# Relu's rows in two buffers, y scaled on ScalarE, the tokens' weights gathered a tile sooner

## The edit

`h_act` gets a second buffer (in the place of constants that are no longer read), and Relu and the store take it by the tile's parity. On SyncE, the fetch of tile t-1 is issued at the head of tile t's turn, before tile t's store and behind the weight loads of the turn before; until now tile t was fetched within its own turn, after its store and one piece of w1. `y_scale` moves from VectorE's turn, where it followed `h_lo` and `x_lo`, to the head of ScalarE's turn. GpSimd gathers the tokens' weights for tile t-5 ahead of the x gather of tile t (before: t-6, last), and scatters tile t-7 (before: t-8). 23 instead of 18 warming matmuls stand ahead of the first tile, and some pieces of the first expert's weights are split one step earlier.

```diff
--- before.py
+++ after.py
@@ -97,7 +97,7 @@
     X0BANK = (0, 5, 6, 7)
 
 
-    WARM, WARM_FIRST, WARM_CODES, WARM_TILES = 8, 4, 12, 18
+    WARM, WARM_FIRST, WARM_CODES, WARM_TILES = 8, 4, 12, 23
     SKIP = 4096
 
     ctx = ExitStack()
@@ -118,11 +118,15 @@
 
 
         ident = sb("ident", [128, 128])
-        warm = sb("warm", [128, 512], BF16)
-        ident_b = sb("ident_b", [QP, QP], BF16)
-        mask = sb("mask", [QP, NT, WIN], BF16)
-        rep = sb("rep", [PC, HALF, 128])
-        rep_r = sb("rep_r", [PC, HALF, 128], F32R)
+
+        with nc.sbuf_tensor("warm", [128, 512], BF16) as warm:
+            with nc.sbuf_tensor("ident_b", [QP, QP], BF16) as ident_b:
+                with nc.sbuf_tensor("mask", [QP, NT, WIN], BF16) as mask:
+                    with nc.sbuf_tensor("rep", [PC, HALF, 128], F32) as rep:
+                        with nc.sbuf_tensor("rep_r", [PC, HALF, 128], F32R) as rep_r:
+                            pass
+        h_act1 = sb("h_act1", [128, F])
+        rest_act = sb("rest_act", [128, 224])
         before = sb("before", [QP, QP])
         ones = sb("ones", [QP, QP])
         codes = sb("codes", [QP, E])
@@ -270,7 +274,7 @@
         x_parts = x_rows.rearrange("n (a c) -> (n a) c", a=QUADS)
         xg = tile_bufs[:, 0:2 * D].rearrange("p (a d) -> p a d", a=2)
         y_out = tile_bufs[:, 2 * D:4 * D].rearrange("p (a d) -> p a d", a=2)
-        h_act = tile_bufs[:, 4 * D:4 * D + F]
+        h_act = [tile_bufs[:, 4 * D:4 * D + F], h_act1]
 
 
         xg_t = [sb("xg_t0", [128, 2, KD * 128], F32R), xg_t1]
@@ -502,10 +506,12 @@
                         sp.sem_inc(s_in[par], 16 * PIECES)
 
             def h_store(t, par):
+
+                wait(sp, s_hp, 16 * QUADS * (t - 1))
                 for n in range(2):
                     wait(sp, s_relu, 2 * t + n + 1)
                     sp.dma_start(h_rows[par, :, n * 512:(n + 1) * 512],
-                                 h_act[:, n * 512:(n + 1) * 512]).then_inc(s_hw[n], 16)
+                                 h_act[par][:, n * 512:(n + 1) * 512]).then_inc(s_hw[n], 16)
 
             def h_back(t, par):
                 wait(sp, s_ht, 2 * t)
@@ -526,6 +532,7 @@
 
             def tile(t, par, w1=True, w2=True):
 
+                h_back(t - 1, 1 - par)
                 h_store(t, par)
                 if t == 1:
                     sp.wait_ge(s_weight_t, 1)
@@ -533,16 +540,13 @@
                         sp.dma_start(w_rows.rearrange("(n s p) o -> s n (p o)", s=2, p=QS)[s],
                                      weight_t[:, 64 * s:64 * s + QS]).then_inc(s_wrow, 16)
                 if w1:
+
                     e, at = next_of(t + 1)
-                    load_next(load_w1, s_w1_in, 1 - par, e, at, 0, 1)
-                h_back(t, par)
-                if w1:
-                    load_next(load_w1, s_w1_in, 1 - par, e, at, 1, PIECES)
+                    load_next(load_w1, s_w1_in, 1 - par, e, at, 0, PIECES)
                 if w2:
                     second(t, par)
 
             h_store(0, 0)
-            h_back(0, 0)
             sp.wait_ge(s_tabs, 2)
             e, at = next_of(1)
             load_next(load_w1, s_w1_in, 1, e, at, 0, PIECES)
@@ -555,6 +559,7 @@
                     with sp.If(used > t):
                         tile(t, t % 2, w1=(t < MT - 1))
                 with sp.If(used == t):
+                    h_back(t - 1, (t - 1) % 2)
                     second(t, t % 2)
 
 
@@ -763,11 +768,11 @@
                                         bounds_check=NTOK - 1, oob_is_err=False).then_inc(s_whole[t], 16)
 
             def step_of(t):
+                if t >= 5:
+                    gather_w(t - 5)
                 gather(t)
-                if t >= 8:
-                    scatter(t - 8)
-                if t >= 6:
-                    gather_w(t - 6)
+                if t >= 7:
+                    scatter(t - 7)
 
             for t in range(2, SURE + 2):
                 step_of(t)
@@ -780,7 +785,7 @@
                 with pool.If(used == t):
 
                     last = min(t + 1, MT - 1)
-                    for i in range(last - 7, t):
+                    for i in range(last - 6, t):
                         scatter(i)
                         if i + 2 < t:
                             gather_w(i + 2)
@@ -891,8 +896,8 @@
                                rows_of(bank[XBANK[k]])).then_inc(s_xt_hi, 1)
                 if k == 1:
                     first_hi(3)
-                elif k in (5, 9, 13, 17):
-                    first_hi((k - 1) // 4 + 3)
+                elif k in (4, 8, 12, 16):
+                    first_hi(k // 4 + 3)
             act.wait_ge(s_cent, 1)
             nc.scalar.activation(expo[:].rearrange("p t e -> p (t e)"), e_buf[:].rearrange("p t e -> p (t e)"),
                                  ACT.Exp).then_inc(s_expl, 1)
@@ -931,8 +936,8 @@
                 for n in range(2):
                     cols = slice(n * 512, (n + 1) * 512)
 
-                    wait(act, s_hw[n], 16 * t)
-                    nc.scalar.activation(h_act[:, cols].rearrange("p (a c j) -> p a c j", a=2, j=32),
+                    wait(act, s_hw[n], 16 * (t - 1))
+                    nc.scalar.activation(h_act[par][:, cols].rearrange("p (a c j) -> p a c j", a=2, j=32),
                                          hidden[:, 2 * n:2 * n + 2], ACT.Relu).then_inc(s_relu, 1)
 
             def h_hi(t, third):
@@ -944,6 +949,13 @@
                                    h_raw[:, n * 512:(n + 1) * 512]).then_inc(s_ht_hi, 1)
 
 
+            def y_scale(t, par, half):
+                wait(act, s_y, t + 1)
+                wait(act, s_out[par], 16 * half)
+                wait(act, s_slot_w[par], 16 * half + 16)
+                nc.scalar.activation(y_out[:, par, :], bank[5 + par][:, :], ACT.Copy,
+                                     scale=slot_w[:, one(t)]).then_inc(s_y_out, 1)
+
 
             act.wait_ge(s_first_hi, FPIECES)
             act.sem_inc(s_w1_hi, PIECES)
@@ -966,6 +978,8 @@
 
 
                 par = j % 2
+                if not isinstance(t, int) or t > 3:
+                    y_scale(t - 4, par, half - 2)
                 relu(t, par)
                 h_hi(t - 1, (j - 1) % 3)
                 if x:
@@ -986,9 +1000,12 @@
                     with act.If(used > t):
                         tile(t, t % 6, t // 2, x=(t < MT - 2), w=(t < MT - 1))
                 with act.If(used == t):
+                    y_scale(t - 4, t % 2, t // 2 - 2)
                     h_hi(t - 1, (t - 1) % 3)
                     split_next_hi(t - 3, (t - 1) // 2, s_w2_in[(t - 1) % 2], s_w2_hi, W1C, W2C)
                     split_next_hi(t - 2, t // 2, s_w2_in[t % 2], s_w2_hi, W1C, W2C)
+                    for i in range(t - 3, t):
+                        y_scale(i, i % 2, i // 2)
 
 
         @block.vector
@@ -1280,14 +1297,6 @@
                     V.tensor_tensor(h_t[third][:, 1, cols], h_raw[:, cols], h_t[third][:, 0, cols].bitcast(F32),
                                     ALU.subtract).then_inc(s_ht_out, 1)
 
-            def y_scale(t, par, half):
-                wait(dve, s_y, t + 1)
-
-                wait(dve, s_out[par], 16 * half)
-                wait(dve, s_slot_w[par], 16 * half + 16)
-                nc.vector.tensor_scalar(y_out[:, par, :], bank[5 + par][:, :], slot_w[:, one(t)], None,
-                                        ALU.mult).then_inc(s_y_out, 1)
-
             def tile(t, j, half, x=True, w=True):
 
 
@@ -1298,8 +1307,6 @@
                 h_lo(t - 1, (j - 1) % 3)
                 if x:
                     x_lo(t + 2, par)
-                if not isinstance(t, int) or t > 3:
-                    y_scale(t - 4, par, half - 2)
                 if w:
                     split_next_lo(t, s_w1_hi, s_w1, 0, W1C)
                 if not isinstance(t, int) or t > 3:
@@ -1350,10 +1357,7 @@
                     h_tr(t - 1)
                     h_lo(t - 1, (t - 1) % 3)
                     split_next_lo(t - 3, s_w2_hi, s_w2, W1C, W2C)
-                    y_scale(t - 4, t % 2, t // 2 - 2)
                     split_next_lo(t - 2, s_w2_hi, s_w2, W1C, W2C)
-                    for i in range(t - 3, t):
-                        y_scale(i, i % 2, i // 2)
 
 
         @block.tensor
```

## The computation

```python
for b in range(B):
    prev_e = -1
    for s in range(S):
        fresh_e = argmax(logits[b, s])
        e = fresh_e if s == 0 or local_gate[b, s] < 0.5 else prev_e
        prev_e = e
        p = softmax(logits[b, s])
        h = maximum(x[b, s] @ w1[e], 0)      # 512 -> 1024
        out[b, s] = p[e] * (h @ w2[e])       # 1024 -> 512
```

## Where the time went without the edit

| what | value |
|---|---|
| median of 3 runs | 486.03 us (485.89 to 491.13) |
| the profiled execution's own time | 483.05 us |
| its span | 481.3 us |
| PE busy | 443.1 us (92%) |
| DVE / ACT / POOL busy | 304.5 / 226.4 / 285.1 us |
| chain of waits: PE / issue / DVE / DMA / SP's queue | 53% / 13% / 9% / 7% / 6% |
| stretch 355 to 380 us: PE, DVE, ACT, POOL busy | 24.88, 19.00, 11.59, 16.43 us |
| the same: DMA share, rate | 0.80, 245 GB/s |
| expert weights | 28 loads of 1024 KB |

### One profiled run, no edit

One profiled execution on the slowest core, in us unless ns is written; L12 is line 12 of the kernel. 1 busy time (PEld: TensorE's weight loads), 2 busy tenths in 40 slices (PEclk: granted clock), 3 DMA queues, 4 the chain that ended last, 5 costly groups with the idle time before them and its releaser, 6 DMA issues.

```text
span 481.3 us, 13293 instructions
## 1 busy us (share of the span) xinstructions
PE 443.1 (92%) x3964; PEld 344.5 (72%) x3971; DVE 304.5 (63%) x507; ACT 226.4 (47%) x400; POOL 285.1 (59%) x320
## 2 busy tenths in 40 slices
PE   7999999999889899999789987999999999989793
PEld 3888888887677447688657764888887877668572
DVE  5688888888646685866715832773495677737330
ACT  3777777787655302445307404532465363624210
POOL 7877777877894014886564473486266837372231
PEclk9999999999989879999899988999999999999997
DMA  8998999895854902577697447865969898584410
GB/s 179 193 203 183 196 189 203 190 205 126 265 145 99 345 5 77 176 227 241 187 278 256 144 127 244 272 168 173 319 224 297 282 297 280 170 280 153 135 37 32
DMA packets 105701, 93.91 MB, mean 195 GB/s; under 512 B 49382, under 2 KB 84198, under 8 KB 105640
## 3 DMA queue, kind: packets, MB, share of 16 engines
q1 hardware_dynamic: 99960, 81.91, 61.3%
q0 software_dynamic: 5680, 11.30, 7.8%
HBM read 71.66 MB, written 22.82 MB: 196 GB/s over the span
## 4 chain that ended last, share of the span: by engine, by line
PE 53%; issue 13%; DVE 9%; DMA 7%; SPq 6%; ACT 4%; another core or an unknown queue 4%; ACTq 1%; DVEq 1%; POOL 0%; POOLq 0%
PE psum L1658 21%; PE psum L1384 5%; DMA w_ring<-moe_w 4%; PE psum L1457 4%; PE psum L1366 3%; DMA h_part<-h_rows 3%; PE psum L1472 3%; PE psum L1420 2%; PE psum L1486 2%; PE psum L1394 2%; DVE w_ring L1245 2%; PE psum L1443 2%; PE psum L1433 2%; ACT w_ring L906 2%
## 5 line engine op out<-in xcount | busy, mean ns | idle before, releaser
L740 POOL DMA_INDIRECT tile_bufs<-x_rows,from_part x92 | 105.9, 1151 | 77.1 <-DVE x_raw L1261 43.7
L1658 PE MATMUL psum<-w_ring,h_t 128*128 x552 | 138.7, 407 | 11.7 <-issue 6.0
L1658 PE MATMUL psum<-w_ring,xg_t 128*128 x552 | 135.6, 399 | 8.3 <-issue 7.9
L1658 PEld LDWEIGHTS psum<-w_ring,h_t 128*128 128x128 f32 x552 | 106.2, 194 | 41.8 <-issue 16.9
L1658 PEld LDWEIGHTS psum<-w_ring,xg_t 128*128 128x128 f32 x552 | 104.0, 190 | 36.5 <-issue 13.4
L1245 DVE TENSOR_TENSOR w_ring<-w_ring (+1 forms) x28 | 63.1, 2295 | 31.4 <-issue 20.7
L906 ACT CAST w_ring<-w_ring (+1 forms) x28 | 52.0, 1909 | 29.6 <-DMA w_ring<-moe_w 23.6
L1273 DVE STREAM_TRANSPOSE h_raw<-h_part 128x512 f32<-128x512 f32 x46 | 29.9, 688 | 52.4 <-DMA h_part<-h_rows 48.2
L935 ACT ACTIVATE tile_bufs<-psum 128x512 f32<-128x512 f32 x46 | 24.9, 594 | 72.9 <-remote 38.4
L746 POOL DMA_INDIRECT out<-tile_bufs,to_row x23 | 30.2, 1312 | 47.3 <-DVE tile_bufs L1288 42.4
L943 ACT CAST h_t<-h_raw 128x512 fp32r<-128x512 f32 x46 | 27.4, 622 | 52.7 <-DVE h_raw L1273 48.0
(11 more groups left out here) (185 smaller groups left out, 613.3 us busy)
## 6 DMA issues: line engine op xcount, KB each, us to landing
w_ring<-moe_w SPq DMA_DIRECT2D x28, 1024.0 KB
h_rows<-tile_bufs SPq DMA_DIRECT2D x46, 256.0 KB
h_part<-h_rows SPq DMA_DIRECT2D x92, 128.0 KB
early<-q SPq DMA_DIRECT2D x32, 144.0 KB, 3.5
early<-k SPq DMA_DIRECT2D x32, 144.0 KB, 3.8
early<-v SPq DMA_DIRECT2D x16, 288.0 KB
x_rows<-early SPq DMA_DIRECT2D x48, 96.0 KB, 2.5
early<-v SPq DMA_DIRECT2D x32, 120.0 KB
```

The costliest lines, as they stand in the source:

```text
L740: pool.indirect_dma_start(xg[:, t % 2, s * 128:(s + 1) * 128], None, x_parts[:, :], bass.IndirectOffsetOnAxis(from_part[:, t, s:s + 1], 0) ...
L1658: ins = mm(bank[b][:, :], rows, w_ring[:, bass.ds(at + (off + c * width + n * 512), 512)], start=(c == 0 and k == 0), stop=(c == chunks - ...
```

## On the chip

New time over old: 1.040, so slower.

The changed kernel takes 505.16 us (median of 10 runs, 500.81 to 510.07) against 485.96 us (10 runs) of the kernel before: ratio 1.040, 95% interval 1.035 to 1.044. It is slower by 19 us; forecast was 4.5 us faster.

A forecast was written before the change was run, and what follows sets the result against it. The prediction took TensorE to set the time in the experts' stage, so only its idle time could be won: 486.0 - 5.4 - 0.15 + 1.0 = 481.5 us, with a range of 476.5 to 487.5 us.

The forecast's parts named there:

- The same holds for the later fetch: it has two turns of slack: Fetch of the hidden rows, issued later: claimed to cost nothing, having two turns of slack; counted as nothing.
- Four gaps that end with VectorE's scaling: TensorE's idle gaps between 225 and 481 us, ended by VectorE's scaling of y: expected to close, -5.4 us.
- It waits only for its own product: Scaling at the head of ScalarE's turn: claimed to wait only for its own product, a turn before the bank is wanted.
- The second Relu buffer: On ScalarE: takes away its wait for the store, 38.4 us; counted as nothing, since TensorE doesn't wait for Relu.
- The last scaling: On the path at the end: about 0.15 us shorter if it takes Relu's 594 ns against 744.
- Five more warming matmuls: Ahead of the first tile: cost up to 1.5 us if its rows are there by then; counted as 1.0 us.
- The weight gather: On GpSimd, ahead of the x gather, which it holds up: claimed to stay more than a turn ahead of its scaling.
- The sentence on the other side: Fetch behind four weight loads lands some 17 us late, costing TensorE 2 us at each of six expert changes: about 493 us.

## Review

### Why the prediction was wrong

The kernel got slower by 4.0% (485.96 to 505.16 us) because the fetch of the hidden rows was issued behind the loads of the next expert's weights, w2's above all. With the two loads of w2 put behind the fetch and nothing else changed but that order, the kernel took 480.5 us, 0.993 times the kernel before. With the fetch back behind the store and one piece of w1 it took 472.5 us, 0.967 times (0.981 by the medians of all runs, which scatter from 465.4 to 482.5 us). With the late fetch and the second Relu buffer as the only parts of the change it took 503.1 us, 1.043 times.

The step that failed is "The same holds for the later fetch: it has two turns of slack", for which nothing was counted. Two turns are the slack to the last reader of the data, the second product of the same tile on TensorE. But the transpose of these rows is an entry in VectorE's fixed order, and behind it stand the splits of x and of the weights; ScalarE's split of the same rows has the next weight split, scaling and Relu behind it. VectorE's idle time at the transpose grew from 48.2 to 125.1 us, and what stood behind came late: at one change of expert TensorE idled 5.07 us for split weights, and its next 24 matmuls took 7.85 us instead of 5.76 at a granted clock of 0.69 (a mean over both levels, 1.2 and 2.4 GHz). Over the whole stage TensorE's idle time between products grew from 9.8 to 20.7 us, the excess of slow products from 3.5 to 8.7, and that of products broken by short stalls from 16.8 to 23.6. The profile names a wait for only 10.8 of the 20.7 us, 6.4 of them for split weights; that the rest comes from the late fetch as well is shown by the run with w2's loads behind the fetch, where the idle time is 6.7 us.

The other steps, as the prediction put them:

- Four gaps that end with VectorE's scaling were to close, -5.4 us. They closed, but two others ended by ScalarE's scaling opened in the last tiles, 3.3 us together. They don't hang on the late fetch alone: with the fetch put back there are two such gaps too, 2.8 us together, and with the fetch behind w1 and ahead of w2 there is none. "It waits only for its own product" was wrong: it also waits for ScalarE's turn before it to end. In the tile looked at, a second product ended at 355.15 us and its scaling began at 371.72, behind the splits of the late rows and of the weights.
- The second Relu buffer was to take away 38.4 us in which ScalarE waited ahead of Relu, and nothing was counted for it. Of these waits 29.1 us remain (16.1 and 13.0); the profile doesn't name what they are for. TensorE has no gap that is put down to Relu, before or after, so the time that was counted, nothing, stands.
- The last scaling, on the path at the end, was to be 0.15 us shorter, by Relu's 594 ns. It takes 685 ns against VectorE's 744: 0.06 us. The Trainium skill, "ScalarE: Activation LUTs", section "What ACT_TABLE_LOAD costs", states that an operand read from a pointer adds about 93 ns to such an instruction; the trace agrees (685 against 592 ns of Relu, which has none).
- Five more warming matmuls were to cost 1.0 us. From the end of the routing products to the first x transposes it takes 5.31 us, before 5.44: they cost nothing, since TensorE still waits 0.34 us for the gathered rows after them.
- The weight gather was to do no harm ahead of the x gather. With the scaling on ScalarE that holds. With the scaling back on VectorE the kernel took 534.6 us, 1.104 times: GpSimd waited 117.5 us for the scaling and VectorE then 91.7 us for x. With GpSimd's old order as well it took 503.1 us.
- The sentence on the other side had the mechanism, the fetch behind four loads, and took 2 us at each of six changes of expert, 493 us. Slower by over 1% was given a chance of 0.14. The transpose began 12.7 us after the issue in the tile looked at, not 17 us, but this one wait cost TensorE 5.07 + 2.1 us and not 2, and a gap of 1.36 us for split weights followed at 398 us. So the direction that came true had been seen, and its price was put too low.

What stays open: the short stalls inside products are put down to issue; they are 16.8 us in the kernel before, 20.6 to 25.3 in the kernels with the scaling on ScalarE, and 8.0 and 2.4 in the two with the late fetch and the scaling on VectorE, where TensorE waits most between products. No run was made on them. Which part of the rest of the change wins the 2 to 3% that show with the fetch put back wasn't parted either, and the trace of that kernel is of an execution of 481.49 us, which doesn't have the gain. At the change of expert looked at the fetch was also issued later after its store (11.4 us, against 7.3 with w2's loads behind it and 4.7 in the kernel before); how much of the loss is that, and how much the queue ahead of it, wasn't measured.

### What to carry to other kernels

Slack is to be measured for the engine that stands at the wait, not for the data's last reader: on an engine with a fixed order, one late input delays everything behind it. In a queue shared by small urgent transfers and large prefetches, try the small one first: with w2's loads behind the fetch 1.040 became 0.993. But a prefetch has slack of its own that can be used up. With w1's loads too put behind the wait for an earlier product and behind the fetch, the splits waited 47.5 us for weights, and the kernel took 1.031 times the time. And parts of a change can need each other: GpSimd's wait for the scaling ahead of the x gather did no harm with the scaling at the head of ScalarE's turn, and with the scaling late in VectorE's turn the kernel took 534.6 us, against 503.1 with GpSimd's old order.

### What the runs showed of the hardware

- Hidden rows fetched as 512 KB in four transfers, with four loads of 1024 KB issued in the 3.6 us ahead of them in the same queue, were transposed 12.7 us after issue. With two such loads issued in the 2.9 us ahead it was 7.7 us, and in the kernel before, with one load 1.5 us ahead, 7.8 us. The order of fetch and w2's loads at six changes of expert was worth 4.7% of the time (1.040 against 0.993).
- After 5.07 us of idling, TensorE's granted clock was 0.50 (1.2 GHz) over the first 3.78 us of work and 0.91 over the next 4 us; these 24 matmuls took 7.85 us against 5.76. After them it was back at 1.00 (2.4 GHz).
- ScalarE's scaling of 128x512 from PSUM by a value per row takes 685 ns, its Relu of the same size 592 ns, VectorE's scaling 744 ns.
